# Row numbers of sorted slots from one 32-bit matmul plane, with three buffers and written-out groups

## The edit

The two bf16 planes (partition number, tile number) become one plane of floats: the one-hot of slot // 128 is scaled on ScalarE by the row number + 1 (`row_no`; second choices N higher), and TensorE multiplies floats by floats. GpSimd's multiplication is gone. In the first stage VectorE makes both comparisons of four tiles in one instruction of 2 x 4 x 128 elements, written as floats; in the second in two instructions of 4 x 72 and 4 x 128. Comparisons and scaled copies have three buffers, and loops are written out. The arithmetic behind the sums is shorter. The columns go from 132 to 128 in the first stage and from 76 to 72 in the second, with four zeroed gather columns behind them.

```diff
+HOT_BUFS = 3
-    HI_COLS = [HALVES * (b + 2) for b in MAXB]
+    HI_COLS = [HALVES * b for b in MAXB]
+    AHEAD = 2 * HALVES
-        lo_hot = [sb(f"lo_hot{u}", [P, ONEHOTS, P], BF16) for u in range(2)]
-        hi_eq = [sb(f"hi_eq{u}", [P, ONEHOTS, max(HI_COLS)], BF16) for u in range(2)]
-        hi_hot = [sb(f"hi_hot{u}", [P, ONEHOTS, 2, max(HI_COLS)], BF16) for u in range(2)]
+        hots = [sb(f"hots{u}", [P, 2, ONEHOTS, P]) for u in range(HOT_BUFS)]
+        hi_rows = [sb(f"hi_rows{u}", [P, ONEHOTS, P]) for u in range(HOT_BUFS)]
+            gp.iota(row_no[:], [[N, CHOICES[0]], [S, B], [1, J]], base=1, channel_multiplier=J, ...)
# GpSimd
-            partition_hots(0)
...
-            partition_hots(1)
# TensorE
-                        ins = mm(ids, lo_hot[u][:, i, :], hi_hot[u][:, i, :, 0:cols],
-                                 start=first and i == 0, stop=last and i == ONEHOTS - 1)
+                n = CHOICES[m] * T // ONEHOTS
+                for g in range(n):
+                    pe.wait_ge(hi_rows_ready[m], g + 1)
                     for i in range(ONEHOTS):
+                        ins = mm(banks[:, 2, 0:cols], hots[g % HOT_BUFS][:, 1, i, :], hi_rows[g % HOT_BUFS][:, i, 0:cols],
+                                 start=g == 0 and i == 0, stop=g == n - 1 and i == ONEHOTS - 1)
                     ins.then_inc(hots_used[m], 1)
# ScalarE
+                for g in range(CHOICES[m] * T // ONEHOTS):
+                    act.wait_ge(hots_ready[m], g + 1)
+                    if g >= HOT_BUFS:
+                        act.wait_ge(hots_used[m], g - HOT_BUFS + 1)
+                    for i in range(ONEHOTS):
+                        t = g * ONEHOTS + i
+                        ins = sc.activation(hi_rows[g % HOT_BUFS][:, i, 0:cols], hots[g % HOT_BUFS][:, 0, i, 0:cols], ACT.Copy,
+                                            scale=row_no[:, t:t + 1])
+                    ins.then_inc(hi_rows_ready[m], 1)
# VectorE
+                for g in range(n // ONEHOTS):
+                    if g >= HOT_BUFS:
+                        dve.wait_ge(hots_used[m], g - HOT_BUFS + 1)
+                    tiles = slice(g * ONEHOTS, (g + 1) * ONEHOTS)
+                    if cols == P:
+                        shape = [P, 2, ONEHOTS, P]
+                        v.tensor_tensor(hots[g % HOT_BUFS][:], column_no[:].unsqueeze(1).unsqueeze(1).to_broadcast(shape),
+                                        slot_hl[:, :, tiles].unsqueeze(3).to_broadcast(shape), ALU.is_equal).then_inc(hots_ready[m], 1)
+                    else:
+                        for k, width in ((0, cols), (1, P)):
+                            shape = [P, ONEHOTS, width]
+                            ins = v.tensor_tensor(hots[g % HOT_BUFS][:, k, :, 0:width], ...)
+                        ins.then_inc(hots_ready[m], 1)
+                v.memset(gather_rows[:, cols:cols + AHEAD], 0)
+                dve.wait_ge(hots_used[m], n // ONEHOTS)
+                ids = banks[:, 2, 0:cols]
-                step(v.tensor_copy(q["id_tile"], ids[:, 1]))
-                ... five more steps ...
+                if CHOICES[m] == 2:
+                    step(v.tensor_scalar(q["id_second"], ids, N + 0.5, float(N), ALU.is_gt, ALU.mult))
+                    step(v.scalar_tensor_tensor(q["id_tok"], ids, -1.0, q["id_second"], ALU.add, ALU.subtract))
+                else:
+                    step(v.tensor_scalar(q["id_tok"], ids, -1.0, None, ALU.add))
+                v.tensor_scalar(gather_rows[:, 0:cols], q["id_tok"], 0.0, None, ALU.max).then_inc(ids_ready[m], 1)
+                step(v.tensor_scalar(q["id_pad"], ids, 0.0, float(PAD_ROW), ALU.is_equal, ALU.mult))
+                v.scalar_tensor_tensor(store_rows[:, 0:cols], ids, -1.0, q["id_pad"], ALU.add, ALU.add).then_inc(ids_ready[m], 1)
```

More of the change, by code:

```diff
@@ L63, in attention_moe_moe @@
     MAXB = [-(-((c * N + E * (BLOCK - 1)) // BLOCK) // 2) * 2 for c in CHOICES]
-    HI_COLS = [HALVES * (b + 2) for b in MAXB]
+    HI_COLS = [HALVES * b for b in MAXB]
+    AHEAD = 2 * HALVES
     assert B == 2 and S % P == 0 and J % GROUP == 0 and D == P + 64 and F % P == 0 and E % 2 == 0
-    assert LAG == FC % HBANKS and K == 7 and NG == 2 * SCALE_ACT and max(HI_COLS) <= 256 and max(MAXB) < 256 and GHALF <= 512 and CHOICES[0] * T < 256
+    assert LAG == FC % HBANKS and K == 7 and NG == 2 * SCALE_ACT and max(HI_COLS) <= P and max(MAXB) < 256 and GHALF <= 512 and CHOICES[0] * T < 256
     assert PAD_ROW > CHOICES[0] * N
@@ L85, in attention_moe_moe @@
         ones = sb("ones", [P, P], BF16)
-        column_no = sb("column_no", [P, max(HI_COLS)], BF16)
-        partition_no = sb("partition_no", [P, 1])
+        column_no = sb("column_no", [P, P], BF16)
         expert_rank = sb("expert_rank", [P, E])
-        tile_no = sb("tile_no", [P, CHOICES[0] * T])
+        row_no = sb("row_no", [P, CHOICES[0] * T])
         table_probe = sb("table_probe", [P, 1])
@@ L155, in attention_moe_moe @@
         slot_hl = sb("slot_hl", [P, 2, CHOICES[0] * T], BF16)
-        gather_rows = sb("gather_rows", [P, max(HI_COLS)], I32)
+        gather_rows = sb("gather_rows", [P, max(HI_COLS) + AHEAD], I32)
         store_rows = sb("store_rows", [P, max(HI_COLS)], I32)
@@ L170, in attention_moe_moe @@
         r.update({n: sb(n, [P, T, E]) for n in ("soft_u", "soft_w", "soft_ln", "soft_d")})
-        lo_hot = [sb(f"lo_hot{u}", [P, ONEHOTS, P], BF16) for u in range(2)]
-        hi_eq = [sb(f"hi_eq{u}", [P, ONEHOTS, max(HI_COLS)], BF16) for u in range(2)]
-        hi_hot = [sb(f"hi_hot{u}", [P, ONEHOTS, 2, max(HI_COLS)], BF16) for u in range(2)]
-        idf = {n: sb(n, [P, max(HI_COLS)]) for n in ("id_tile", "id_second", "id_t", "id_batch", "id_tok", "id_pad")}
+        hots = [sb(f"hots{u}", [P, 2, ONEHOTS, P]) for u in range(HOT_BUFS)]
+        hi_rows = [sb(f"hi_rows{u}", [P, ONEHOTS, P]) for u in range(HOT_BUFS)]
+        idf = {n: sb(n, [P, max(HI_COLS)]) for n in ("id_second", "id_tok", "id_pad")}
         consts_step = sem("consts_step")
@@ L218, in attention_moe_moe @@
         table_ready = [sem(f"table_ready{m}") for m in range(2)]
-        hi_eqs = [sem(f"hi_eqs{m}") for m in range(2)]
-        tile_hots_ready = [sem(f"tile_hots_ready{m}") for m in range(2)]
-        partition_hots_ready = [sem(f"partition_hots_ready{m}") for m in range(2)]
         hots_ready = [sem(f"hots_ready{m}") for m in range(2)]
+        hi_rows_ready = [sem(f"hi_rows_ready{m}") for m in range(2)]
         hots_used = [sem(f"hots_used{m}") for m in range(2)]
@@ L383, in _ @@
                              pattern=[[1, P]], channel_multiplier=-1)
-            gp.iota(column_no[:], [[1, max(HI_COLS)]], base=0, channel_multiplier=0, allow_small_or_imprecise_dtypes=True)
-            gp.iota(partition_no[:], [[1, 1]], base=0, channel_multiplier=1, allow_small_or_imprecise_dtypes=True)
+            gp.iota(column_no[:], [[1, P]], base=0, channel_multiplier=0, allow_small_or_imprecise_dtypes=True)
             gp.iota(expert_rank[:], [[-1, E]], base=E, channel_multiplier=0, allow_small_or_imprecise_dtypes=True)
-            gp.iota(tile_no[:], [[1, CHOICES[0] * T]], base=1, channel_multiplier=0,
+            gp.iota(row_no[:], [[N, CHOICES[0]], [S, B], [1, J]], base=1, channel_multiplier=J,
                     allow_small_or_imprecise_dtypes=True).then_inc(consts_ready, 1)
@@ L416, in _ @@
             gp.tensor_tensor(w2_hl[0][:, :, 1, :], raw2[:], w2_hl[0][:, :, 0, :].bitcast(F32), ALU.subtract).then_inc(weights_ready, 1)
[L418 to L426, removed]
             def mixture(m, to, limit, written):
@@ L769, in mixture, with hot_rows @@
                 expert_blocks(act, ends, one_block, take_half_results)
-            def tile_hots(m):
+            def hot_rows(m):
                 cols = HI_COLS[m]
[L774 to L782, removed]
+                for g in range(CHOICES[m] * T // ONEHOTS):
[7 more added lines that the diff above has]
+                    ins.then_inc(hi_rows_ready[m], 1)
             def softplus_exp():
@@ L796, in _ @@
             sc.copy(emb_t3[DB:P, :, E:2 * E], turned).then_inc(emb_ready, 1)
-            tile_hots(0)
+            hot_rows(0)
             mixture(0)
@@ L830, in _ @@
                 ins.then_inc(gated, 1)
-            tile_hots(1)
+            hot_rows(1)
             mixture(1)
@@ L960, in positions @@
                 cols = HI_COLS[m]
[L962 to L989, removed]
-                q = {k: a[:, 0:cols] for k, a in idf.items()}
@@ L991, in positions @@
-                step(v.tensor_copy(q["id_tile"], ids[:, 1]))
[L992 to L1002, removed]
+                for g in range(n // ONEHOTS):
[9 more added lines that the diff above has]
+                            shape = [P, ONEHOTS, width]
+                            ins = v.tensor_tensor(hots[g % HOT_BUFS][:, k, :, 0:width], column_no[:, 0:width].unsqueeze(1).to_broadcast(shape),
```

(2 more changed lines are left out.)

## What the kernel has to compute

```python
x = attention(x, weight_gen)                        # (7168, 192)
# first mixture: two experts a row
noisy = x @ w_gate + log1p(exp(x @ w_noise)) * noise
top2 = argpartition(-noisy, 2, axis=1)[:, :2];  top2_w = softmax of the two
for e in range(E):
    for k in range(2):
        mask = top2[:, k] == e
        out[mask] += top2_w[mask, k, None] * (maximum(x[mask] @ w1[e], 0) @ w2[e])
# second mixture: one expert a row, by cosine similarity with 8 embeddings
expert_idx = argmax(xn @ en.T / tau, axis=1);  gate_w = its softmax weight
for e in range(E):
    mask = expert_idx == e
    out[mask] = gate_w[mask, None] * (maximum(x[mask] @ v1[e], 0) @ v2[e])
```

## The kernel as it stood

| what | before |
|---|---|
| median time of 3 runs (1260.13 to 1262.2) | 1260.13 us |
| the profiled execution's time / its span | 1260.83 us / 1259.1 us |
| TensorE matmuls busy | 1095.6 us (87%) |
| VectorE busy | 791.9 us (63%) |
| ScalarE busy | 553.8 us (44%) |
| GpSimd busy | 579.1 us (46%) |
| first stage of one-hots, first comparison to last matmul's end | 160.0 to 219.8 us: 59.8 us |
| second stage of one-hots, likewise | 905.6 to 926.8 us: 21.3 us |
| chain that ended last: VectorE `lo_hot` and `hi_eq` | 2% and 2% |
| first `hi_eq` of the first stage, before GpSimd begins | 0.70 us |

### Profiler output for the unedited kernel

One profiled execution on the slowest core, in us unless ns is written; L12 is line 12 of the kernel. 1 busy time (PEld: TensorE's weight loads), 2 busy tenths in 40 slices (PEclk: granted clock), 3 DMA queues, 4 the chain that ended last, 5 costly groups with the idle time before them and its releaser, 6 DMA issues.

```text
span 1259.1 us, 27767 instructions
## 1 busy us (share of the span) xinstructions
PE 1095.6 (87%) x7950; PEld 1020.7 (81%) x7950; DVE 791.9 (63%) x1446; ACT 553.8 (44%) x1543; POOL 579.1 (46%) x676
## 2 busy tenths in 40 slices
PE   1899045899999999999999999968169999999997
PEld 1566012799999999999999999947049999999997
DVE  8998899545546464645545464466975655466763
ACT  2122155445445454544445354446554544455552
POOL 5778066344444444444444444400544444444444
PEclk9999555999999999999999999979569999999998
DMA  9111200311313131131313111164603313115421
GB/s 327 66 51 63 59 0 0 91 38 41 95 44 96 38 102 41 40 92 41 99 44 91 38 40 42 43 215 138 233 19 94 97 38 97 41 41 150 126 65 36
DMA packets 51185, 97.85 MB, mean 78 GB/s; under 512 B 9651, under 2 KB 33051, under 8 KB 50876
## 3 DMA queue, kind: packets, MB, share of 16 engines
q1 hardware_dynamic: 33084, 61.77, 16.3%
q0 software_dynamic: 18048, 35.42, 10.0%
HBM read 69.62 MB, written 29.10 MB: 78 GB/s over the span
## 4 chain that ended last, share of the span: by engine, by line
PE 76%; DVE 14%; issue 3%; POOL 2%; DMA 2%; ACT 1%; DVEq 1%; ACTq 0%; SPq 0%; POOLq 0%
PE banks L623 22%; PE banks L625 11%; PE banks L609 8%; PE banks L611 7%; PE banks L610 7%; PE banks L615 7%; PE banks L614 7%; DVE prods L874 3%; PE banks L534 2%; DVE lo_hot L974 2%; POOL prods L408 2%; PE banks L593 2%; PE banks L594 2%; DVE hi_eq L967 2%; PE banks L575 1%
## 5 line engine op out<-in xcount | busy, mean ns | idle before, releaser
L1042 DVE SCALAR_TENSOR_TENSOR h_lo<-banks,h_hi 128x256 fp32r<-128x256 f32 x736 | 312.5, 425 | 369.9 <-ACT h_hi L761 367.0
L761 ACT ACTIVATE h_hi<-banks 128x256 fp32r<-128x256 f32 x736 | 283.7, 385 | 451.3 <-PE banks L615 451.3
L623 PE MATMUL banks<-w_hl,h_hi 128*128 128x384 f32 x1472 | 468.3, 355 | 0.0
L625 PE MATMUL banks<-w_hl,h_lo 128*128 128x192 f32 x1472 | 370.7, 252 | 0.0
L625 PEld LDWEIGHTS banks<-w_hl,h_lo 128*128 128x128 f32 x1472 | 279.1, 190 | 0.0
L623 PEld LDWEIGHTS banks<-w_hl,h_hi 128*128 128x128 f32 x1472 | 276.6, 188 | 0.3
L433 POOL DMA_INDIRECT x_slots<-token_rows,gather_idx x192 | 194.2, 1012 | 105.3 <-POOL gather_idx L430 76.0
L609 PE MATMUL banks<-x_hi_a,w_hi 128*128 (+1 forms) x736 | 226.3, 308 | 1.8 <-DVE x_hl_b L1010 1.7
L610 PE MATMUL banks<-x_hi_a,w_lo 128*128 (+1 forms) x736 | 206.6, 281 | 0.0
L611 PE MATMUL banks<-x_lo_a,w_hi 128*128 (+1 forms) x736 | 206.1, 280 | 0.0
L614 PE MATMUL banks<-x_hl_b,w_hi 128*128 (+1 forms) x736 | 205.3, 279 | 0.0
(11 more groups left out here) (171 smaller groups left out, 1422.0 us busy)
## 6 DMA issues: line engine op xcount, KB each, us to landing
raw<-in_moe_w SPq DMA_DIRECT2D x17, 768.0 KB
choices<-choice_rows SPq DMA_DIRECT2D x28, 384.0 KB, 3.8
raw<-in_moe_w SPq DMA_DIRECT2D x17, 512.0 KB
raw<-in_moe_w SPq DMA_DIRECT2D x34, 256.0 KB
x_halo<-in_x SPq DMA_DIRECT2D x2, 2688.0 KB, 15.3
token_rows<-stage SPq DMA_DIRECT2D x14, 384.0 KB, 2.3
token_rows<-rows SPq DMA_DIRECT2D x14, 384.0 KB, 3.9
x_slots<-token_rows,gather_idx POOLq DMA_INDIRECT x192
```

Source lines behind the costliest of these rows:

```text
L623: mm(y[:, i, 0:2 * D], h_hi[:, c % HBUFS, t], w2_hl[u][:, c, :, :], start=c == 0, stop=False)
L625: ins = mm(y[:, i, 0:D], h_lo[:, c % HBUFS, t], w2_hl[u][:, c, 0, :], start=False, stop=c == FC - 1)
L761: sc.activation(h_hi[:, c % HBUFS, :], banks[:, c % HBANKS, 0:BLOCK], ACT.Relu).then_inc(h_hi_ready[m], 1)
L1042: v.scalar_tensor_tensor(h_lo[:, c % HBUFS, :], banks[:, c % HBANKS, 0:BLOCK], 0.0, h_hi[:, c % HBUFS, :].bitcast(F32), ALU.max, ALU.subtr ...
```

## Timing with the edit

Faster: a run takes 1.7% less time than it did.

The kernel after takes 1240.29 us (median of 6 runs, 1238.61 to 1240.85), the kernel before 1262.0 us (6 runs, 1260.13 to 1262.77). The ratio is 0.9827, with a 95% interval of 0.9816 to 0.9839: faster by 1.7%, or 21.7 us. The profiled executions have spans of 1239.1 and 1259.1 us.

A forecast was written before the change was run, and what follows sets the result against it. VectorE set the old period, 2.09 us a group; the three-buffer loop would allow 1.35. Savings of 19.6 and 3.3 (stages), 1.2 and 1.0 (arithmetic), slow groups costing 3: 1260.1 - 25.1 + 3 = 1238 us, range 1230 to 1254.

The forecast's parts named there:

- GpSimd was what stretched the comparison: One-hot stages before: the 132-column comparison took 0.70 us with GpSimd idle and 1.5 us otherwise, put down to GpSimd.
- The durations of the single steps: One-hot group: comparison about 1.2 us, copies about 1.25, eight matmul records 0.86 at 2.4 GHz or 1.7 at 1.2 GHz.
- The loop over three buffers: One-hot groups: comparison, copy and matmul take about 4 us, so three buffers allow 1.35 us a group; first stage saves 19.6.
- TensorE's clock in the first stage: First one-hot stage: the load keeps TensorE nearly always busy, so its clock rises after some groups.
- TensorE's clock in the second stage: Second one-hot stage: nearly always busy, TensorE's clock rises after some groups; stage takes 18.0 us, saving 3.3.
- a low clock in both stages: Both one-hot stages at 1.2 GHz: periods of 1.75 us, first saves only 9, second loses 4; kernel 1255 us.
- The arithmetic between the last sum and the gather rows: After each one-hot stage, up to the gather rows: shorter arithmetic, 2.1 us before, saves 1.2 and 1.0 us.
- the 3 us for slow groups: Start of the one-hot stages: groups at the slow clock cost about 3 us in all.
- The feared case: One-hot stages: low-clock float weight loads don't overlap matmuls; 3.4 us a group, kernel about 1325; slower by over 0.2%: 0.04.

## Afterwards

### Why the forecast of 1238 us was near, and which of its steps failed

The cause of the gain is the first one-hot stage, 59.8 to 39.4 us, and two parts of the change make it together. The one 32-bit plane takes GpSimd's multiplication away, which had blocked VectorE's comparisons; the third buffer lets the three engines overlap. Neither alone makes the kernel faster: three buffers and written-out groups with the old planes took 1261.24 us against 1261.43 for the kernel before, both stages unchanged, and one plane with two buffers 1262.39 against 1261.19. In that last kernel the first stage was 4.3 us shorter than before, of the 20.4, and the second 9.9 us longer. With the multiplication put back beside the new kernel the stage took 57.1 us and the kernel 1258.13. Two smaller parts were not taken away by themselves. Writing out the groups was worth 12.6 us with one plane and two buffers (1262.39 against 1274.95 us in loops); with three buffers no run has loops. And joining the two comparisons into one of 1.22 us, where the old two take 0.70 + 0.68 when nothing stretches them, would be worth 28 x 0.16 = 4.5 us, an estimate.

Point by point:

- That GpSimd was what stretched the comparison from 0.70 to 1.5 us: right, and shown on the new comparison. Putting an unrelated GpSimd multiplication back stretched it from 1.22 to 2.00 us.
- The durations of the single steps: right, but for one. The joint comparison, put at 1.2 us, took 1.22; a group's copies, put at 1.25 us, took 1.28; eight matmul records at the low clock (a group of four float matmuls), put at 1.7 us, took 1.71. At the high clock they were put at 0.86 us; their weight loads alone took 0.97.
- The loop over three buffers, that is the time from a comparison over its copies and matmuls until its buffer is free again: the mechanism was right and the size a little off. I had 4 us, or 1.35 us a group; it measured 3.79 and 1.263, which is 2.3 us over 27 groups. That the loop sets the pace is shown by two groups in 3.79 us with two buffers. What I did not see is that it also keeps a bad start: a fourth buffer saved 3.4 us, not the 1 us that 0.04 us a group makes.
- TensorE's clock in the first stage, forecast to rise after some groups: right. It rose in the fourth group, 5.1 us after the first matmul.
- TensorE's clock in the second stage: this step failed. I said that busy matmuls would raise the clock as dense ones had before the products; those were ten of 512 bf16 columns each. In the second stage the matmuls were busy without a pause for 24.2 us and stayed at 1.2 GHz, and the stage took 26.45 us, 4.8 longer than before, where I had it 3.3 shorter. I had put a low clock in both stages as a case of its own (1255 us, which leaves out the 2.2 us of the shorter arithmetic; with them it is 1253) with a loss of 4 in this one, and should have judged the two stages apart: 128 columns move behind each load of weights in the first, 72 in the second. Moving 128 columns in the second, 56 of them useless, raised the clock and cut the stage to 19.8 us and the kernel to 1233.76.
- The arithmetic between the last sum and the gather rows: 1.2 and 1.3 us saved, where I had 1.2 and 1.0.

The total came out near 1238 in part by luck, because errors cancel. The forecast was a saving of 22.1 us, and the profiled executions differ by 20.0. The second stage came out 6.6 us worse than forecast (4.8 us lost, where 3.3 less half of the 3 us for slow groups was to be saved), the first 2.3 us better (20.4 saved against 19.6 less the other half), the arithmetic 0.3 us better, and the stretches that the change doesn't touch were 2.0 us shorter, where I had nothing. The medians differ by 21.7 us, 1.7 more than these two executions. The feared case, float weight loads that don't overlap at the low clock, did not come: a record took 0.216 us there, not 0.43.

The Trainium skill, "TensorE: Matmul & The Clock Gate", section "Part 1: The HAM clock gate (the "warmup" mystery)", says that the clock follows how busy the engine has been recently. The first stage agrees: it was busy from 163.05 us on and at 1.00 from 168.1 us on. In the second the records show the engine busy all the time and the clock low, so a busy share of 1.00 in a profile is not enough to forecast the clock.

### What to carry to other kernels

When three engines hand a tile round, write down the whole loop (here 3.79 us) beside the busiest engine (1.22 us) and take as many buffers as their ratio asks for, rounded up: here it is 3.1, three buffers just missed it and four made up for the slow start as well. Check first that the busiest engine isn't stretched by a neighbour, since then buffers do nothing (1261.24 us against 1261.43 here). Look at the granted clock for each stretch of matmuls, with its columns for each load of weights: here float matmuls of 72 columns stayed at half the clock through 24.2 us without a pause, and moving 56 useless columns more made the stage 6.7 us shorter. And count VectorE comparisons with two SBUF inputs and GpSimd arithmetic beside them as nearly one after the other: here a comparison of 1.22 us and a multiplication of 1.06 us took 2.00 us together.

### What the runs showed of the hardware that was not expected

- Matmuls of 72 float columns, a load of 128 x 128 floats ahead of each record, ran 24.2 us without a pause at a granted clock of 0.50. With 128 columns the clock was at 1.00 in the fourth group, 4.0 us (second stage) and 5.1 us (first stage) after the first matmul, and a second stage that does 1.8 times the column work took 6.7 us less. Why was not separated further than to the number of columns.
- Sixty dummy matmuls ahead brought the clock to 1.00, and in the idle time behind them it was at 0.50 again 2.5 us after the last; the 72-column matmuls that followed did not bring it back. With 128 columns it also fell, 2.8 us after the last dummy, and was back some 3.4 us later. An idle time of 1.2 us in the first stage did not lower it.
- A GpSimd multiplication of 528 bf16 elements took 1.06 us alone and 2.04 beside VectorE's comparisons, which went from 1.22 to 2.00 us; the profile shows both engines as busy meanwhile.
- Written-out groups were 12.6 us faster than hardware loops with the same two buffers (1262.39 against 1274.95), and in the first stage the granted clock was steady at 1.00 with the one and went between 0.50 and 0.90 with the other. In the second stage, with the clock at 0.50 in both, the loops cost 0.12 us a group.
